# Decays of the first four jobs as sums of logarithms on TensorE

**Trace summary.** The page is one execution under the profiler, slowest core; times in us unless marked ns, Lnnn a source line. Parts: engine busy times, 40 slices in busy tenths (PEclk is TensorE's granted clock), DMA queues, the critical chain, the costliest instruction groups (busy, mean ns, idle before and its releaser), DMA issues.

```text
span 887.2 us, 16294 instructions
## 1 busy us (share of the span) xinstructions
PE 877.2 (99%) x6286; PEld 728.8 (82%) x6286; DVE 604.7 (68%) x1073; ACT 596.1 (67%) x1026; POOL 66.6 (8%) x75
## 2 busy tenths in 40 slices
PE   8899999999999999999999999999999999999998
PEld 8788888888888888888788888888888888888886
DVE  8978544445544445332143799999898898898886
ACT  6776555565455555544566787887887887877874
POOL 3132111111111111110000000000000000000000
PEclk9999999999999999999999999999999999999999
DMA  8644221121212111100223201101001001000001
GB/s 252 186 150 131 89 81 44 45 80 47 74 54 80 44 44 44 59 13 1 92 90 105 91 19 36 37 0 36 37 1 37 35 1 37 36 0 1 36 1 36
DMA packets 25155, 50.65 MB, mean 57 GB/s; under 512 B 2690, under 2 KB 3170, under 8 KB 25074
## 3 DMA queue, kind: packets, MB, share of 16 engines
q1 hardware_dynamic: 25074, 49.56, 17.8%
HBM read 40.11 MB, written 9.44 MB: 56 GB/s over the span
## 4 chain that ended last, share of the span: by engine, by line
PE 96%; DVE 2%; issue 1%; POOL 0%; ACT 0%; ACTq 0%; DVEq 0%; POOLq 0%
PE ps L1012 45%; PE ps L1031 44%; PE ps L987 2%; PE ps L960 2%; PE ps L983 2%; PE ps L946 1%; PE ps L1002 1%; DVE work L695 1%; DVE causal L684 0%; DVE work L725 0%; DVE work L733 0%; DVE work L711 0%; DVE work L727 0%; DVE work L740 0%; DVE work L707 0%
## 5 line engine op out<-in xcount | busy, mean ns | idle before, releaser
L1012 PE MATMUL ps<-xs,w_hi 128*128 128x512 f32 x1152 | 359.3, 393 | 1.5 <-issue 1.5
L1012 PEld LDWEIGHTS ps<-xs,w_hi 128*128 128x128 f32 x1152 | 213.0, 188 | 45.5 <-issue 2.1
L1012 PE MATMUL ps<-xs,w_lo 128*128 128x512 f32 x576 | 224.1, 389 | 0.0
L1031 PE MATMUL ps<-g_hi,w_lo 128*128 128x512 f32 x576 | 224.1, 389 | 0.0
L1031 PE MATMUL ps<-g_hi,w_hi 128*128 128x512 f32 x576 | 224.1, 389 | 0.0
L1031 PE MATMUL ps<-g_lo,w_hi 128*128 128x512 f32 x576 | 224.1, 389 | 0.0
L784 DVE TENSOR_TENSOR g_lo<-gb,g_hi 128x512 fp32r<-128x512 f32 x96 | 68.1, 709 | 217.4 <-ACT gb L539 217.4
L534 ACT ACTIVATE rb<-ps 128x512 f32<-128x512 f32 x96 | 57.3, 597 | 163.6 <-PE ps L1012 163.6
L1012 PEld LDWEIGHTS ps<-xs,w_lo 128*128 128x128 f32 x576 | 108.1, 188 | 22.7
L1031 PEld LDWEIGHTS ps<-g_hi,w_hi 128*128 128x128 f32 x576 | 108.1, 188 | 22.5
L1031 PEld LDWEIGHTS ps<-g_hi,w_lo 128*128 128x128 f32 x576 | 108.1, 188 | 22.4
(11 more groups left out here) (68 smaller groups left out, 771.0 us busy)
## 6 DMA issues: line engine op xcount, KB each, us to landing
work<-fkq SPq DMA_DIRECT2D x71, 224.0 KB, 3.4
stage<-w SPq DMA_DIRECT2D x24, 384.0 KB, 3.1
work<-v_tok SPq DMA_DIRECT2D x24, 256.0 KB, 4.2
x_scratch<-yo SPq DMA_DIRECT2D x6, 768.0 KB, 3.7
xs<-x_scratch SPq DMA_DIRECT2D x6, 768.0 KB, 4.5
out<-work SPq DMA_DIRECT2D x17, 256.0 KB, 2.1
yo<-w SPq DMA_DIRECT2D x8, 384.0 KB, 4.7
out<-work SPq DMA_DIRECT2D x2, 128.0 KB, 2.0
```

Of the source, the lines that this page charges most:

```text
L1012: ins = nc.tensor.matmul(bank, w[:, f, k * P:(k + 1) * P], xs[:, half, part, k, :], start=k == 0 and i == 0, stop=k == KT - 1 and i == 2)
L1031: ins = nc.tensor.matmul(ps[:, 5 + d, :], w[:, f, cols], g[:, slot, :], start=f == 0 and i == 0, stop=f == NF - 1 and i == 2)
```

**Timings so far.**

- time, median of 3: 888.37 us
- profiled execution, time: 888.9 us
- profiled execution, span: 887.2 us
- PE (TensorE matmul) busy: 877.2 us, 99%
- DVE (VectorE) busy: 604.7 us, 68%
- ACT (ScalarE) busy: 596.1 us, 67%
- POOL (GpSimd) busy: 66.6 us, 8%
- PE share of the chain that ended last: 96%
- feed-forward products (L1012 and L1031) in that chain: 45% and 44%
- granted TensorE clock: full speed (2.4 GHz) in all slices

**Computes.**

```python
# batch 4, heads 8, seq 768, head_dim 48; d_model 384, d_ff 2048, float32
f = 1.0 / (1.0 + np.exp(-f_logit))
for t in range(S):
    state = f[:, :, t, :, None] * state + np.einsum('bhd,bhe->bhde', k[:, :, t], v[:, :, t])
    y[:, :, t] = np.einsum('bhd,bhde->bhe', q[:, :, t], state)
x = y.transpose(0, 2, 1, 3).reshape(B * S, H * D)
# first feed-forward
r = np.maximum(x @ moe_w_in, 0.0);  x = (r * r) @ moe_w_out
# second feed-forward
h = x @ moe2_w_in;  out = (h * np.tanh(log1p(exp(h)))) @ moe2_w_out
```

**Patch.** For jobs 0 to 3 the logits of f also arrive laid out by tokens (`f_tok`: 128 tokens by 4 x 112 channels). ScalarE takes exp(-x), VectorE caps it, ScalarE takes ln(1 + .), and TensorE multiplies it with a triangular matrix of ones, which gives the sum of logarithms for each token in the layout of channels. ScalarE reads this sum twice from PSUM: exp gives m, exp(-.) gives p. The scan, the inverse, the logarithm of m and the correction of p by a residual go in these four jobs. Their keys are all made by VectorE, with the bound on m in the same instruction; the queries take one instruction instead of two. Two clears move from GpSimd to VectorE, two small writes of the mask from VectorE to ScalarE. The order of loads, of ScalarE's stages, of transposes and increments, and the PSUM banks of these jobs are new; `increments(1)` to `increments(3)` stand behind `values(3)`, and ScalarE writes out the transposed keys of jobs 2 and 3 behind the second weight tile. Jobs 4 to 23 and the feed-forward products compute what they did.

```diff
-    IDLE = [10, 6, 6, 4, 6, 4, 3]
+    IDLE = [6, 3]
     LIMIT = 8.0e16
     BOUND = 1.0e18
+    CAP = 1.0e17
...
+        def ps_sums(j):
+            return ps[0:R, (0, 1, 4, 7)[j], :].rearrange("p (n t) -> p n t", t=C)
+
         def kv_bank(j):
 
-            return (0, 1, 3, 3)[j] if j < B else begin[j + 1] % 2
+            return (3, 3, 6, 6)[j] if j < B else begin[j + 1] % 2
...
+        tri = rb[:, 0:C]
+
+        def f_rows(j):
+
+            return (fb if j < 2 else eb)[:, j % 2, :, :].rearrange("p n t -> p (n t)")[:, 0:NP * R]
+
         def key_rows(j):
-
-            if j in (2, 3):
-                return gb[:, j % 2, 0:NP * R].rearrange("p (n r) -> p n r", r=R)
             return ktT[:, j % 2, :, :]
 
         def v_rows(j):
-
-            if j in (2, 3):
-                return (kb[:, 0, :, :] if j == 2 else fb[:, 1, :, :]).rearrange("p n (a c) -> p (n a) c", a=2)
-            return vb[:, j % 2, :, :]
+            return gb[:, j - 2, :].rearrange("p (h c) -> p h c", c=DV) if j in (2, 3) else vb[:, j % 2, :, :]
...
-            load_f(0)
-            load_f(1)
+            load_f_tok(0)
+            load_f_tok(1)
+            load_f_tok(2)
             load_k(0)
+            load_q(0)
+            load_f_tok(3)
             load_k(1)
-            load_q(0)
-            load_f(2)
             load_q(1)
-            load_f(3)
+            load_q(2)
+            load_v(0)
             load_k(2)
-            load_v(0)
+            load_v(1)
             load_k(3)
-            load_q(2)
+            load_q(3)
             load_w(0)
-            load_v(1)
-            load_q(3)
+            load_v(2)
+            load_v(3)
             load_w(1)
+            load_f(4)
             load_w(2)
-            load_v(3)
-            load_f(4)
-            load_v(2)
+            load_k(4)
+            load_q(4)
             load_w(3)
-            load_q(4)
+            load_v(4)
+            load_f(5)
             load_k(5)
-            load_k(4)
-            load_v(4)
             load_q(5)
-            load_f(5)
             for k in range(SPLIT):
...
-            nc.gpsimd.memset(st[:], 0.0).then_inc(s_["st_zeroed"], 1)
-            nc.gpsimd.memset(am[:], 0.0).then_inc(s_["st_zeroed"], 1)
...
-            decayed_keys(2)
-            decayed_keys(3)
...
+            def first_exponential(j):
+                act.wait_ge(ft_in[j], 16)
+                nc.scalar.activation(f_rows(j), f_rows(j), ACT.Exp, scale=-1.0).then_inc(s_["ft_exped"], 1)
+
+            def first_logarithm(j):
+                act.wait_ge(s_["ft_capped"], j + 1)
+                nc.scalar.activation(f_rows(j), f_rows(j), ACT.Ln, bias=1.0).then_inc(s_["ft_logged"], 1)
+
+            def first_growth(j):
+                act.wait_ge(s_["sums_done"], j + 1)
+                wait(act, s_["kt_ready"], j - 1)
+                wait(act, s_["ends_kept"], j - 1)
+                nc.scalar.activation(mb[0:R, j % 2, :, :], ps_sums(j), ACT.Exp).then_inc(s_["m_ready"], 1)
+
+            def first_decay(j):
+                wait(act, s_["pc_ready"], j - 1)
+                nc.scalar.activation(pb[0:R, j % 2, :, :], ps_sums(j), ACT.Exp, scale=-1.0).then_inc(s_["p_ready"], 1)
+
+            def ends_out(j):
+                act.wait_ge(s_["m_ready"], j + 1)
+                nc.scalar.activation(ends[0:R, j, :], mb[0:R, j % 2, :, C - 1], ACT.Copy).then_inc(s_["ends_kept"], 1)
...
-            inverse_decay(0)
-            inverse_decay(1)
-            decay(0)
+
+            act.wait_ge(s_["const_ready"], 4)
+            nc.scalar.activation(causal[HC:P, 0, :], causal[HC:P, 1, :], ACT.Copy).then_inc(s_["causal_ready"], 1)
+            nc.scalar.activation(causal[HC:P, 2, :], causal[HC:P, 1, :], ACT.Copy, scale=0.0, bias=1.0).then_inc(s_["causal_ready"], 1)
+            first_exponential(0)
+            first_exponential(1)
+            first_logarithm(0)
+            first_logarithm(1)
+            first_exponential(2)
+            first_growth(0)
+            first_decay(0)
+            first_logarithm(2)
+            first_growth(1)
+            first_decay(1)
+            ends_out(0)
+            first_exponential(3)
+            first_growth(2)
+            first_decay(2)
+            first_logarithm(3)
+            ends_out(1)
             keys_out(0)
-            decay(1)
-            inverse_decay(2)
+            first_growth(3)
+            first_decay(3)
             keys_out(1)
-            inverse_decay(3)
-            decay(2)
-            keys_out(2)
-            decay(3)
-            keys_out(3)
+            x1_hi(0)
             weights_hi(0)
-            x1_hi(0)
-            weights_hi(1)
             x1_hi(1)
-            weights_hi(2)
+            ends_out(2)
+            ends_out(3)
             x1_hi(2)
             x1_hi(3)
+            weights_hi(1)
+            keys_out(2)
+            keys_out(3)
+            weights_hi(2)
             inverse_decay(4)
...
-            dve.wait_ge(s_["const_ready"], 2)
-            nc.vector.tensor_copy(causal[HC:P, 0, :], causal[HC:P, 1, :]).then_inc(s_["causal_ready"], 1)
-            nc.vector.memset(causal[HC:P, 2, :], 1.0).then_inc(s_["causal_ready"], 1)
+            parts = halves(am[:, :, :, :, :].rearrange("p j b n t -> p (j b n) t"))
+            nc.vector.memset(parts[0:HC, :, 2, :], 0.0).then_inc(s_["st_zeroed"], 1)
+            nc.vector.memset(parts[HC:P, :, 0, :], 0.0).then_inc(s_["st_zeroed"], 1)
+            nc.vector.memset(st[:], 0.0).then_inc(s_["st_zeroed"], 1)
+
+            def first_cap(j):
+                dve.wait_ge(s_["ft_exped"], j + 1)
+                nc.vector.tensor_scalar(f_rows(j), f_rows(j), CAP, None, ALU.min).then_inc(s_["ft_capped"], 1)
+
+            def first_keys(j):
+                dve.wait_ge(k_in[j % 2], 16 * (j // 2 + 1))
+                dve.wait_ge(s_["m_ready"], j + 1)
+                wait(dve, s_["kT_done"], j - 1)
+                wait(dve, s_["a_done"], j - 1)
+                nc.vector.scalar_tensor_tensor(out=kt[0:R, j % 2, :, :], in0=mb[0:R, j % 2, :, :], scalar=BOUND,
+                                               in1=kb[0:R, j % 2, :, :], op0=ALU.min, op1=ALU.mult).then_inc(s_["kt_ready"], 1)
+
+            def first_queries(j):
+                dve.wait_ge(q_in[j % 3], 16 * (j // 3 + 1))
+                dve.wait_ge(s_["p_ready"], j + 1)
+                nc.vector.scalar_tensor_tensor(out=qb[0:R, j % 3, :, :], in0=pb[0:R, j % 2, :, :], scalar=-1.0,
+                                               in1=qb[0:R, j % 3, :, :], op0=ALU.mult, op1=ALU.mult).then_inc(s_["qt_ready"], 1)
+                nc.vector.tensor_scalar(pc[0:R, j % 4, :], pb[0:R, j % 2, :, C - 1], -1.0, None, ALU.mult).then_inc(s_["pc_ready"], 1)
...
+                if j < B:
+                    pe.wait_ge(s_["p_ready"], j + 1)
+                    wait(pe, s_["kT_out"], j - 1)
+                else:
                     pe.wait_ge(s_["xs_split"], j - 1 if j > B + 1 else 1)
                 if j == B:
                     pe.wait_ge(s_["r1_ready"], 2)
                 if j == B + 1:
                     pe.wait_ge(s_["kT_out"], B + 1)
+
+                for n in (0, 2, 1, 3):
+                    if j < B and n % 2 == 1:
+                        for at in (0, HC):
+                            ins = nc.tensor.matmul(ps_k(j)[at:at + HC, n, :], kt[0:R, j % 2, n, HC - at:C - at], ident[0:R, 0:R],
+                                                   start=True, stop=True, skip_group_check=True, tile_position=(0, at))
+                    else:
+                        ins = nc.tensor.transpose(ps_k(j)[:, n, :], kt[0:R, j % 2, n, :], ident[0:R, 0:R])
...
+            def sums(j):
+                pe.wait_ge(s_["ft_logged"], j + 1)
                 for n in range(NP):
-                    ins = nc.tensor.transpose(ps_k(j)[:, n, :], kt[0:R, j % 2, n, :], ident[0:R, 0:R])
-                ins.then_inc(s_["kT_done"], 1)
+                    ins = nc.tensor.matmul(ps_sums(j)[:, n, :], f_rows(j)[:, R * n:R * n + R], tri, start=True, stop=True)
+                ins.then_inc(s_["sums_done"], 1)
...
+                if j < B:
+                    pe.wait_ge(s_["kT_out"], j + 1)
+                    pe.wait_ge(s_["a_out"], 3 if j < 2 else 4)
...
-            scan(0)
+            first_cap(0)
+            first_cap(1)
+            first_cap(2)
             first_keys(0)
-            scan(1)
+            first_queries(0)
             first_keys(1)
-            first_residual(0)
-            queries(0)
-            queries_refined(0)
-            first_residual(1)
-            queries(1)
-            queries_refined(1)
-            scan(2)
+            first_queries(1)
+            first_cap(3)
             mask(0)
-            scan(3)
+            first_keys(2)
+            first_queries(2)
             mask(1)
-            first_residual(2)
-            queries(2)
-            queries_refined(2)
-            first_residual(3)
-            queries(3)
-            queries_refined(3)
```

(116 more changed lines are left out.)

31 lines of the change are left out of this document (5 added, 26 removed).

**Forecast.** The prediction took ScalarE's queue as the new limit of the start: first product 5.7 us earlier, near 24.7 us, less 0.5 us for stalls, leaving 5.2 us: 888.4 - 5.2 = 883.2 us, range 880.5 to 886.6.

**After the run.** Run time stayed within half a per cent, down by 0.22%.

The changed kernel takes 886.39 us (median; single runs from 884.64 to 888.91) against 888.34 us of the kernel before (887.33 to 890.53) on the same chip. The ratio is 0.9978, 95% interval 0.997 to 0.9985: a gain of 1.95 us where 5.2 us were forecast. The profiled execution has a span of 885.0 us against 887.2 us.

A forecast was written before the change was run, and what follows sets the result against it.

The forecast's parts named there:

- The stretch before the first product is all that can give time: Start of the kernel: feed-forward products from 30.36 us on are left alone, so only the time before them can shrink.
- without a gap: Feed-forward products: TensorE was said to work on them with no idle time from 30.36 us on.
- VectorE's scans, residuals and the slow copy leave the chain: Early jobs on VectorE: 12.2 us in four jobs and the 3.25 us copy go; 14 us in place of 21.
- ScalarE sets the start, its fourth decay is out near 15 us: Start: ScalarE's queue is the new limit; first growth near 7.3 us, passes of 0.63 us, fourth decay near 15 us.
- The last mask ends near 20.6 us: Early jobs on VectorE: after the fourth decay near 15 us, VectorE ends its last mask near 20.6 us.
- Values and ScalarE's high part follow until 22.2 us: Behind the last mask, near 20.6 us: values and ScalarE's high part were to be done by 22.2 us.
- in its place: Before the first product: the issue gap of 1.81 us may stay where it was.
- Weight tile and two key evacuations hold the last increments: Ahead of the first product: 1.9 us on ScalarE delay the last increments; product starts near 24.7 us, 5.7 us earlier.
- 0.5 us for stalls in the first iterations: First iterations: 0.5 us taken off because VectorE has four states, a weight split and a scan before the first low part.
- The strongest way to a slower end: Start: reordered loads leave weights, keys or logits late, products start early but stop repeatedly, 890.5 us; chance of slower 0.05.

**Why the prediction was wrong about the size.**

The kernel became faster as forecast, by 1.95 us instead of 5.2. The first feed-forward product started at 28.69 us; the forecast had 24.7. The main cause is that the forecast laid the start out on ScalarE and VectorE and gave TensorE no time of its own beyond the sums: after the change TensorE is the chain from 12.65 us on. Of the 4.0 us by which the first product was late, TensorE's queue of small products took 2.3 us, and 1.9 us are two gaps (0.37 and 1.55 us) at the ends of blocks of 256 instructions; 0.2 us came back elsewhere.

Step by step:

- "The stretch before the first product is all that can give time": right as far as the traces show. It gave 1.67 us of the 2.2 us between the two profiled spans. The other 0.49 us is a gap where each engine reads a flag in the middle of the kernel, 1.54 us before and 1.05 us after; it is scatter, since another execution of the changed kernel had 1.47 us there. The forecast's "without a gap" for the products overlooked this gap, which cost it nothing.
- "VectorE's scans, residuals and the slow copy leave the chain": right. With GpSimd's clears held back in the kernel before, so that the copy is fast (0.19 us instead of 3.25), that kernel alone took 887.65 us, a ratio of 0.9991, and its first product started 1.17 us earlier.
- "ScalarE sets the start, its fourth decay is out near 15 us": right in time, 14.9 us, wrong in rank. From 12.65 to 26.16 us TensorE was busy without a pause but for two gaps.
- "The last mask ends near 20.6 us": this step failed. TensorE's queue between 12.65 and 21.68 us (sums, scores, keys and values of four jobs, 0.83 to 1.13 us a group, and a gap of 0.37 us) was not in the sum. The mask, which waited for the last of these scores, began 2.6 us late, at 21.83 us, and ended at 23.39. The queue's own late start is at most 0.58 us of this: so long TensorE was idle ahead of the last sums, which hung on a load that landed at 10.90 us.
- "Values and ScalarE's high part follow until 22.2 us": they ended at 26.33, 4.1 us late: the 2.6 us above and a gap of 1.55 us inside the values of job 2. The forecast had seen such a gap before, 1.81 us in the last increments, and let it stand "in its place", but its 24.7 us is added up without any time for it. The gap has no place in the work, it has one in the count of instructions: with nine idle products fewer in the changed kernel it moved about nine matmuls on and ended at the same 24.57 us; with 29 fewer in the kernel before it vanished, and the first product started 1.11 us earlier. In all traces such gaps stand 256 instructions apart, and a packet of 16 KB on the instruction queue starts 2.2 to 2.9 us ahead of the end of each. Cutting TensorE's wait makes it reach the end of the block sooner, and the block doesn't come sooner by as much. Why a packet starts when it does is not settled: with the loads behind the second weight tile held back it came 1.2 us instead of 2.6 us after the block before, and that gap was gone, but in one trace it came 1.3 us after with the DMA engines full. The Trainium skill's page "Runtime: NRT & Kernel Launch", section "Instruction fetch mechanics", describes blocks of this size and calls the crossing mostly hidden. In the start of this kernel it cost up to 1.8 us.
- "Weight tile and two key evacuations hold the last increments": right. From the end of the high part to the first product 2.5 us were forecast, 2.36 measured. But it was not the only limit at that place: with the evacuations moved ahead the kernel took 886.16 us against 886.39, since a gap of 1.27 us stood behind the wait.
- "0.5 us for stalls in the first iterations": not seen in the changed kernel, since its products start late enough. It showed when the first product started at 26.52 us (job 1's increments and the written-out keys earlier, three idle products fewer): the first product down then waited for VectorE's states and scan and started at 33.44 instead of 35.01 us, and the kernel took 886.49 us.
- The strongest way to a slower end, late weights that make the products stop: it didn't occur in the changed kernel, but holding loads back on top of earlier increments brought it about (891.08 us; the chain ran 4.33 us through the load of weight tile 2).

Two things stay open. It is not shown that all of the 4.0 us would have reached the end: variants without held loads whose first product came up to 2.2 us earlier than the changed kernel's had medians at most 0.5 us below it, inside the intervals. And the spread of single runs of the changed kernel, 884.64 to 888.91 us, is explained in part only. Four of its 20 runs list a mean granted clock under full, 0.996 to 0.999, and took 886.47 to 888.28 us, but the slowest run had the full clock. At least three of the experiments' profiled executions show TensorE's clock at the lower of its two levels (1.2 instead of 2.4 GHz, a granted clock of 0.50 in a stretch) after a gap or a wait, and there up to 2.7 us of product time was lost.

**What to carry to other kernels.**

When work leaves one engine's queue, add up the queues of all the others for the same stretch before taking the difference as gain, TensorE's first: here a group of 16 small float32 matmuls cost it about a microsecond and 64 instructions. In a start full of loads and small matmuls treat the instruction stream as a load of its own: count the instructions ahead of the critical place, and look for gaps (up to 1.8 us here) at every 256 of them, that is at every 64 such matmuls. An idle stretch that the profile puts down to nothing, and that moves with the count when idle products are added or taken away, is of this kind. Fewer and wider matmuls move it too, but neither that (64-row increments, 885.94 us) nor any new order brought a gain over the changed kernel that was clear of the noise. Releasing one limit of this start did not show at the end; holding loads back moved the gap, cost the weights their time, and most of those runs list a mean granted clock under full. A difference between two single traces at a place that the change doesn't touch, as the 0.49 us at the branch, is to be checked against a second trace of the same kernel before it is booked as gain.

**What the runs showed of the hardware.**

- TensorE's idle time without a releaser inside a run of ready matmuls was the end of a block of instructions: 256 instructions apart, counting matmuls, weight loads and the sequencer's waits, and 5.2 to 5.5 us from block to block where it was placed with the loads running, against 3.9 us that TensorE needed for one.
- The gap at the flag's branch was 1.54 us before and 1.05 us after, with the same code on both sides of it, and 1.47 us in another execution of the changed kernel; over fourteen traces it went from 1.05 to 1.70 us. The Trainium skill, page "Runtime: NRT & Kernel Launch", section "Instruction fetch mechanics", says that a taken branch breaks the fetch in sequence. That this is the reason for the gap was not tested.
- A VectorE copy of 64x64 took 3.25 us while GpSimd cleared 3584 columns (1.38 + 1.81 us); with the clears behind it, it took 0.19 us and left the chain.
- With TensorE at work for 0.24 of 2 us, the granted clock of the next 2 us was 0.50; a kernel with a gap of 1.82 us behind a wait of 1.43 us ran its first 27 products in 9.00 instead of 6.32 us.
